# Moving the next pair's sums and low halves of v from GpSimd to VectorE in a fused attention and two-layer kernel

**Profiler page.** How to read it: one execution, slowest core, us unless ns; L and a number is a source line. 1 busy time by engine, 2 the same in 40 slices (tenths; PEclk the granted TensorE clock), 3 DMA queues, 4 the chain that set the end, 5 groups by cost and what they waited for, 6 DMA issues and landing times.

```text
span 1083.2 us, 13878 instructions
## 1 busy us (share of the span) xinstructions
PE 1076.2 (99%) x4888; PEld 904.1 (83%) x4888; DVE 819.2 (76%) x1251; ACT 578.6 (53%) x995; POOL 162.4 (15%) x166
## 2 busy tenths in 40 slices
PE   9999999999999999999999999999999999999998
PEld 8978878888888888887888888888888888899898
DVE  6898789986678776568787567877667877766877
ACT  7886665555454445454545455444555444545443
POOL 6441225510002210002120000221000111000000
PEclk9999999999999999999999999999999999999999
DMA  8724633444234333243433423333422343422430
GB/s 321 281 79 170 238 127 131 166 174 138 103 107 141 132 132 113 101 141 102 136 104 104 138 102 136 112 132 103 141 102 103 136 136 105 142 102 100 143 130 34
DMA packets 30437, 144.55 MB, mean 133 GB/s; under 512 B 3232, under 2 KB 4256, under 8 KB 30368
## 3 DMA queue, kind: packets, MB, share of 16 engines
q1 hardware_dynamic: 30368, 143.67, 38.1%
HBM read 119.14 MB, written 24.51 MB: 133 GB/s over the span
## 4 chain that ended last, share of the span: by engine, by line
PE 95%; DVE 2%; ACT 1%; issue 1%; DMA 0%; SPq 0%; DVEq 0%; ACTq 0%
PE ps L1130 31%; PE ps L1134 30%; PE ps L1131 30%; PE ps L1158 2%; PE ps L1154 0%; PE ps L1153 0%; PE ps L1155 0%; PE ps L1138 0%; DVE u L878 0%; DMA kq<-in_kq_dram 0%; DVE ring L948 0%; DVE u L872 0%; DVE gp L913 0%; ACT blocks L605 0%; ACT yx L561 0%
## 5 line engine op out<-in xcount | busy, mean ns | idle before, releaser
L1130 PE MATMUL ps<-yx,ring 128*128 128x512 f32 (+1 forms) x504 | 195.6, 388 | 0.5 <-DVE u L878 0.2
L1134 PE MATMUL ps<-yx,ring 128*128 128x512 f32 (+1 forms) x504 | 194.5, 386 | 0.7 <-DVE yx L863 0.7
L1131 PE MATMUL ps<-yx,ring 128*128 128x512 f32 (+1 forms) x504 | 194.2, 385 | 0.0
L913 DVE TENSOR_TENSOR gp<-blocks,gp 128x512 fp32r<-128x512 f32 (+1 forms) x192 | 130.4, 680 | 74.1 <-ACT blocks L605 72.6
L623 ACT ACTIVATE gp<-second 128x512 fp32r<-128x512 f32 (+1 forms) x144 | 89.2, 624 | 176.0 <-DVE second L925 175.2
L599 ACT ACTIVATE gp<-blocks 128x512 fp32r<-128x512 f32 (+1 forms) x144 | 89.1, 619 | 131.7 <-DVE blocks L884 107.0
L1134 PE MATMUL ps<-gp,wo_hi 128*128 128x512 f32 (+1 forms) x384 | 147.9, 385 | 0.0
L1130 PE MATMUL ps<-gp,wo_hi 128*128 128x512 f32 (+1 forms) x384 | 147.9, 385 | 0.0
L1131 PE MATMUL ps<-gp,wo_lo 128*128 128x512 f32 (+1 forms) x384 | 147.8, 385 | 0.0
L872 DVE TENSOR_TENSOR u<-ps,s 128x512 f32<-128x512 f32 (+1 forms) x120 | 81.4, 678 | 83.4 <-PE ps L1134 83.2
L1130 PE MATMUL ps<-vx,ring 128*128 128x512 f32 (+1 forms) x336 | 130.0, 387 | 0.6 <-DVE u L878 0.6
(11 more groups left out here) (130 smaller groups left out, 1751.3 us busy)
## 6 DMA issues: line engine op xcount, KB each, us to landing
ring<-weight_slots SPq DMA_DIRECT2D x100, 896.0 KB, 4.6
weight_slots<-ring SPq DMA_DIRECT2D x20, 896.0 KB, 4.7
kq<-in_kq_dram SPq DMA_DIRECT2D x23, 512.0 KB, 5.3
v_raw<-in_v_dram SPq DMA_DIRECT2D x10, 512.0 KB, 4.7
out_dram<-second SPq DMA_DIRECT2D x5, 1024.0 KB, 9.0
piece<-in_w_out_dram SPq DMA_DIRECT2D x14, 256.0 KB, 3.4
w_in_raw<-in_w_in_dram SPq DMA_DIRECT2D x2, 1024.0 KB, 10.4
raw_gate<-in_w_gv_dram SPq DMA_DIRECT2D x6, 256.0 KB, 4.4
```

What stands on the lines that cost most here:

```text
L913: nc.vector.tensor_tensor(g_block(group, b, 1), block_tile(group, b), g_block(group, b, 0).bitcast(F32), ALU.subtract).then_inc(g_split, 1)
L1130: nc.tensor.matmul(acc, w_h, x_h, start=start, stop=False, skip_group_check=more)
L1131: nc.tensor.matmul(acc, w_l, x_h, start=False, stop=False, skip_group_check=more)
L1134: return nc.tensor.matmul(acc, w_h, x_l, start=False, stop=stop, skip_group_check=more)
```

**Old kernel.**

- time, median of 3 (range): 1084.77 us (1084.54 to 1085.45)
- profiled execution: 1084.94 us, span 1083.2 us
- busy: TensorE / VectorE / ScalarE / GpSimd: 1076.2 / 819.2 / 578.6 / 162.4 us
- granted TensorE clock in all 40 slices: 9 tenths or more
- chain that ended last: TensorE 95%, VectorE 2%
- GpSimd, low halves of v (L452): 35 instructions, 50.3 us, mean 1436 ns
- VectorE busy in 174 to 188 us (first pair, gate and value): 13.38 of 14.00 us
- VectorE busy in 364 to 378 us (second pair, gate and value): 10.67 of 14.00 us

**Reference program.**

```python
def _attn_ref(q, k, v, tau):
    qn = q / (np.linalg.norm(q, axis=1, keepdims=True) + 1e-06)
    kn = k / (np.linalg.norm(k, axis=1, keepdims=True) + 1e-06)
    s = kn.transpose(0, 2, 1) @ qn / tau          # 256 x 256, over 6016 tokens
    s = s - s.max(-1, keepdims=True)
    a = np.exp(s)
    a /= a.sum(-1, keepdims=True) + 1e-09
    return v @ a                                  # 6016 x 256

def _moe_ref(x, w_in, w_out):                     # 256 -> 2048 -> 256
    h = x @ w_in
    return np.maximum(0.01 * h, h) @ w_out

def _moe2_ref(x, w_gate, w_val, w_out):           # 256 -> 1536 -> 256
    gate = 1.0 / (1.0 + np.exp(-(x @ w_gate)))
    return gate * (x @ w_val) @ w_out

# reference = _moe2_ref(_moe_ref(_attn_ref(q, k, v, tau), ...), ...), all float32
```

**Change tried.** The four sums and the seven low halves of the next pair's v leave the GpSimd list. VectorE gets them, one each at two places of a step: after the low halves of the previous value group and ahead of `last_sums(gate)`, and after the first two low halves of the value group. The first step has only the second place. The low half of v has one semaphore for all pairs.

```diff
         def v_done(engine, p, m):
-            if p == 0:
-                engine.wait_ge(v_split_dve, m + 1)
-            else:
-                engine.wait_ge(v_split_pool, 7 * (p - 1) + m + 1)
+            engine.wait_ge(v_split_dve, 7 * p + m + 1)
...
                 for j in range(GG):
                     for kind in ("gate", "value"):
-                        n = 2 * j + (kind == "value") - 1
-                        if p < LAST and n >= 0:
-                            beside_first_sums((kind, p, j))
-                            if n < 4:
-                                v_sums_(p + 1, n)
-                            else:
-                                v_lo(p + 1, n - 4)
                         if p == 0 and kind == "gate" and 1 < j + 1 < GG:
                             slot_sums_(("value", 0, j + 1))
...
+            def v_lo(p, m):
+                n = HALVES[p]
+                dve.wait_ge(v_sums, 4 * p + 4)
+                dve.wait_ge(v_hi, 7 * p + m + 1)
+                nc.vector.tensor_tensor(vx[:, 1, m, 0:n], v_input(p, m), vx[:, 0, m, 0:n].bitcast(F32),
                                         ALU.subtract).then_inc(v_split_dve, 1)
+
+            def v_ahead(kind, p, j):
+
+                n = 2 * j + (kind == "value") - 1
+                if p < LAST and n >= 0:
+                    if n < 4:
+                        v_sums_(p + 1, n)
+                    else:
+                        v_lo(p + 1, n - 4)
...
                         p_mult(before, 3)
                         p_lo(before, 2)
                         p_lo(before, 3)
+                        v_ahead("gate", p, j)
                     last_sums(gate)
                     if p == 0 and 1 < j + 1 < GG:
                         slot_lo_(("gate", 0, j + 1))
...
                     last_sums(value)
                     for b in first:
                         p_lo(value, b)
+                    v_ahead("value", p, j)
                     if j == GG - 1:
                         p_mult(value, 2)
                     if p == 0 and 1 < j + 1 < GG:
```

More of the change, by code:

```diff
@@ L205, in build @@
         slot_step, slot_sums, slot_hi, slot_lo = (sem(n) for n in ("slot_step", "slot_sums", "slot_hi", "slot_lo"))
-        v_sums, v_hi, v_split_dve, v_split_pool = (sem(n) for n in ("v_sums", "v_hi", "v_split_dve", "v_split_pool"))
+        v_sums, v_hi, v_split_dve = (sem(n) for n in ("v_sums", "v_hi", "v_split_dve"))
         y12_copied, y_sums, y_hi, y_split_dve, y_split_pool = (
@@ L459, in y_lo @@
                                         ALU.subtract).then_inc(y_split_pool, 1)
-            def beside_first_sums(group):
-                pool.wait_ge(u2_added, X[group] + 1)
             def slot_sums_(group):
@@ L805, in _, with v_sums_ @@
                                     ALU.add).then_inc(norm_sum, 1)
-            def v_sums_(which):
-                v11, t2_, v12, t1, v21, t4, v22 = (v_input(0, m) for m in range(7))
+            def v_sums_(p, which):
+                v11, t2_, v12, t1, v21, t4, v22 = (v_input(p, m) for m in range(7))
                 if which == 0:
-                    dve.wait_ge(v_in, 16 * CB)
+                    dve.wait_ge(v_in, 16 * CB * (p + 1))
                     nc.vector.tensor_tensor(t1, v12, v11, ALU.subtract).then_inc(v_sums, 1)
                 elif which == 1:
-                    dve.wait_ge(v_sums, 1)
+                    dve.wait_ge(v_sums, 4 * p + 1)
                     nc.vector.tensor_tensor(t2_, v22, t1, ALU.subtract).then_inc(v_sums, 1)
@@ L818, in v_sums_ @@
                 else:
-                    dve.wait_ge(v_sums, 2)
+                    dve.wait_ge(v_sums, 4 * p + 2)
                     nc.vector.tensor_tensor(t4, v21, t2_, ALU.subtract).then_inc(v_sums, 1)
[L822 to L826, removed]
-                                        ALU.subtract).then_inc(v_split_dve, 1)
+            def v_lo(p, m):
[3 more added lines that the diff above has]
+                nc.vector.tensor_tensor(vx[:, 1, m, 0:n], v_input(p, m), vx[:, 0, m, 0:n].bitcast(F32),
+                                        ALU.subtract).then_inc(v_split_dve, 1)
+            def v_ahead(kind, p, j):
[5 more added lines that the diff above has]
+                        v_lo(p + 1, n - 4)
             def first_slot_sums():
@@ L956, in _ @@
             for which in range(3):
-                v_sums_(which)
+                v_sums_(0, which)
             dve.wait_ge(tau_in, 16)
@@ L980, in _ @@
                 nc.vector.tensor_reduce(negmax[:, c:c + 1], e[:, c, :], AX_X, ALU.max, negate=True).then_inc(att_step, 1)
-            v_sums_(3)
+            v_sums_(0, 3)
             for n in range(EARLY):
@@ L993, in _ @@
             w_in_lo_(3)
-            v_lo(0)
-            v_lo(1)
+            v_lo(0, 0)
+            v_lo(0, 1)
             w_in_lo_(4)
@@ L998, in _ @@
             first_slot_sums()
-            v_lo(2)
+            v_lo(0, 2)
             slot_lo_(("h", 0, 0))
-            v_lo(3)
+            v_lo(0, 3)
             w_in_lo_(6)
@@ L1004, in _ @@
             u2_add(("h", 0, 0))
-            v_lo(4)
+            v_lo(0, 4)
             u3_add(("h", 0, 0))
-            v_lo(5)
+            v_lo(0, 5)
             c22_add(("h", 0, 0))
-            v_lo(6)
+            v_lo(0, 6)
             slot_lo_(("h", 0, 1))
```

**Forecast.** TensorE was taken to bound the kernel; the first pair's four steps (3.8 us) and step 0's 0.60 made 4.4 us, less 0.5 for hidden ScalarE waits left 3.9: 1088.7 us, range 1086.6 to 1090.8.

**Outcome.** New time over old: 1.0071, so slower.

The changed kernel takes 1092.94 us (median of 5 runs, 1092.07 to 1093.48) against 1084.54 us (1084.15 to 1085.45): a ratio of 1.0071, 95% interval 1.0060 to 1.0082, or 8.4 us more. That is the forecast direction and more than twice the forecast size (3.9 us). The profiled execution spans 1091.1 us against 1083.2 us.

A forecast was written before the change was run, and what follows sets the result against it.

The forecast's parts named there:

- TensorE bounds the kernel: Whole kernel: TensorE is busy 1076.2 of 1083.2 us, so VectorE's added work counts only where TensorE waits.
- GpSimd's work was off the path: GpSimd's low halves, 1436 ns each, were off the path, so taking them away gives nothing back.
- the first pair has no room: First pair, steps 1 to 4: VectorE, also making slot low halves, runs 0.94 us over TensorE's step, 3.8 us in all.
- The way to no slowdown that the prediction named: TensorE needs operands late enough to swallow the first pair's delay before step 5: 1085.0 us; within 0.2% given 0.15.
- 0.60 us for the first step's addition: First pair, step 0: nothing buffers its one addition, so its 0.60 us counts too, making 4.4 us.
- a step of 15.90 us in the first pair: First pair, steps 1 to 4: VectorE's 14.70 us plus 1.20 for two additions, against TensorE's 14.96.
- 0.5 us off for waits that the delay would hide: VectorE's waits on ScalarE inside the stream vanish behind the delay: about 0.5 us off, leaving 3.9.
- the last step takes up its own additions: First pair's last step: without slot work, it absorbs its own additions at no cost.
- nothing in the later pairs: Second and later pairs: each added 0.60 us falls into a VectorE wait for TensorE, 1.55 or 0.83 us: no loss.

**Why the prediction had the direction right and the size wrong.**

**The main cause.** The change costs 8.4 us (1084.54 to 1092.94) mainly because VectorE, which also makes low halves of weight slots in the first pair's gate and value, has no room there for eleven more subtractions, so that TensorE waits for one of VectorE's sums in steps 1 to 5 (a step is one gate and one value group). In the traces 5.46 of 7.9 us fall into this stage (from one marked copy of ScalarE to the next, 172.89 us before, 178.35 after). With only the first pair's eleven subtractions back on GpSimd the kernel took 1088.16 us beside 1085.42 for the kernel before, and the stage 172.95 us. Another 2.2 us come from one badly placed subtraction in each of four later pairs: this is the largest term of the loss that the forecast put at nothing. With both mended and the other 44 subtractions still on VectorE, the time was that of the kernel before (ratio 0.9996, 0.9987 to 1.0005).

**Right: TensorE bounds the kernel, GpSimd's work was off the path, and the first pair has no room.** TensorE's waits for the second sum of a group grew from 0.8 us in 2 places to 4.7 us in 10. Cutting the slot operations from 896 to 256 columns, with the additions in their places, left 1.64 of the first pair's 5.46 us; moving the gate's additions behind the sums that other engines wait for left 5.35. So what binds in this stage is how much VectorE has to do. Place counts too, through what runs beside it: behind those sums VectorE no longer waited 0.24 us, but the addition took 0.89 us instead of 0.68 and the slot operation 1.35 instead of 1.08. The way to no slowdown that the prediction named, a delay swallowed before step 5, did not come: TensorE waits from step 1 on.

**Right in size: 0.60 us for the first step's addition.** The product of TensorE that needs the sum behind it started 0.81 us after the matmul before it instead of 0.23, a stall of 0.58 us.

**Wrong: a step of 15.90 us in the first pair.** The prediction added twice 0.60 to a step of 14.70 us. Measured were 16.34, 16.17, 16.33 and 15.37 us, 16.05 on average. The old steps were 14.73 us on average, so the base was right and the term that was too small is the price of the two additions: 1.32 us a step, not 1.20. The 0.60 us from one start to the next had been read in a stretch where the neighbours were not slowed by GpSimd. The added operation behind the value group's low halves stands where GpSimd makes the next slot's sums, and took 0.87 us of the stream (0.95 long instead of 0.68). With GpSimd's sums cut to 8 columns that step fell from 16.34 to 15.40 us and the stage by 2.94 us. The old step held such stretching already (a slot operation of 1.35 us at 173.02), so not all of the 2.94 us is an error of the sum: four steps at 0.15 us more than forecast make 0.6 us.

**Wrong: 0.5 us off for waits that the delay would hide.** The prediction took off 0.5 us for VectorE's waits on ScalarE. No such relief shows: the wait of 0.16 us for ScalarE in each step of the kernel before is there after the change too (0.15 to 0.16 us). A second wait, of 0.24 us for ScalarE's copy, appeared instead, which the slot operation before it, then free of GpSimd and 0.2 us shorter, made good.

**Wrong: the last step takes up its own additions.** Step 5, which has no slot work, began late, and its additions came on top. Four of the output products at the end of the stage, from 240.25 us on, start 0.06, 0.11, 0.16 and 0.11 us late, about 0.45 us together.

**Wrong: nothing in the later pairs.** The prediction let every addition fall into one of VectorE's waits for TensorE. The waits of 1.55 and 0.83 us were read in the middle of the second pair's stage, and there the additions do fit: at 381.59 us 0.23 of the 0.83 us is left. But the one addition of step 0 falls just ahead of the first sum of step 1, where VectorE waited for nothing even before (331.63 us in the second pair). Why VectorE is late there, perhaps from the work at the turn of the pair, was not tried. It cost each of four pairs some 0.5 us (2.19 us together). Put ahead of the value group's first sum instead, where VectorE waits 0.69 us, it cost the later pairs nothing by the trace (680.60 us for the four intervals, against 680.62 before and 682.81 with the change), and that kernel took 4.6 us over the one before instead of 8.4.

Put together: 3.9 us were forecast. The relief that did not come (0.5), the longer steps (0.6), the end of the stage (0.45) and the later pairs (2.2) bring it to 7.65, against 7.9 in the traces.

**Where GpSimd's stretching comes from.** The Trainium skill says in "GPSIMD Engine Reference", section "Key points", that GpSimd shares its SBUF interfaces with VectorE and that VectorE instructions with two inputs in SBUF contend with it. The trace agrees: subtractions of two SBUF tiles went from 0.68 to 0.95 us and from 1.08 to 1.34 beside GpSimd. In the kernel before, VectorE's additions with a PSUM input kept their 0.69 us beside a GpSimd subtraction:

```profile
167.52 1.29 POOL L443 TENSOR_TENSOR v_raw<-v_raw 128x512 f32<-128x512 f32 x1 [0.49 <-DVE u L872]
```

```profile
167.55 0.69 DVE L878 TENSOR_TENSOR u<-ps,u 128x512 f32<-128x512 f32 x1
168.34 0.69 DVE L884 TENSOR_TENSOR second<-ps,u 128x512 f32<-128x512 f32 x1
```

That the old list had GpSimd's v work released by the first of these additions fits this; that it was placed so for this reason was not tried.

**What to carry to other kernels.**

Before work is moved onto an engine, read its idle time at each place where the work lands, in every stage and at the first and last step of each: a wait in the steady middle says nothing about the turn. One stage with extra work of its own can hold most of the loss, and there the price of an added operation is its length next to whatever else runs at that moment. When a loss has two causes, mend both at once in one run: that the time came back to 0.9996 of the kernel before is what closed the account.

**What was not expected of the hardware.**

A VectorE subtraction of two SBUF tiles grew beside GpSimd by about the same 0.2 to 0.27 us whether it had 512 columns (from 0.68 to between 0.88 and 0.95 us) or 896 (from 1.08 to between 1.28 and 1.35). In the other direction GpSimd's 128-column sums took 0.46 us beside VectorE's additions with a PSUM input and 0.7 to 1.3 beside its subtractions of SBUF tiles. Cut to 8 columns they took 0.20 us beside the additions and still 0.46 to 0.93 us beside those subtractions.
